# Filler products at the start of TensorE's queue, and another order and form of the routing's one-hot tiles

**Profile.** One profiled execution on the slowest core, in us unless ns is written; L12 is line 12 of the kernel. 1 busy time (PEld: TensorE's weight loads), 2 busy tenths in 40 slices (PEclk: granted clock), 3 DMA queues, 4 the chain that ended last, 5 costly groups with the idle time before them and its releaser, 6 DMA issues.

```text
span 800.6 us, 14741 instructions
## 1 busy us (share of the span) xinstructions
PE 781.9 (98%) x5244; PEld 709.3 (89%) x5245; DVE 527.2 (66%) x922; ACT 379.3 (47%) x720; POOL 143.4 (18%) x209
## 2 busy tenths in 40 slices
PE   5999999899999999999999999999999999999998
PEld 4899987699999999998888888888888888888898
DVE  6788887757454543647878888666766765676542
ACT  4777774546444454535444445332443443344232
POOL 5544441413324123100000001000200100010021
PEclk9999999799999999999999999999999999999999
DMA  9777761664533442531111111101210210120011
GB/s 217 183 206 199 199 210 53 158 200 168 187 119 117 157 143 93 198 116 31 53 39 41 41 40 61 57 21 40 79 33 27 66 55 20 40 80 20 0 40 40
DMA packets 60094, 77.02 MB, mean 96 GB/s; under 512 B 12785, under 2 KB 49678, under 8 KB 58894
## 3 DMA queue, kind: packets, MB, share of 16 engines
q1 hardware_dynamic: 55694, 65.37, 27.3%
q0 software_dynamic: 4352, 11.04, 4.4%
HBM read 66.92 MB, written 9.48 MB: 95 GB/s over the span
## 4 chain that ended last, share of the span: by engine, by line
PE 95%; ACT 2%; issue 1%; DVE 1%; DMA 1%; POOL 0%; ACTq 0%; DVEq 0%
PE sums L1184 9%; PE high_banks L1184 9%; PE sums L1125 9%; PE low_banks L1114 7%; PE scores L1114 7%; PE scores L1178 6%; PE scores L1177 6%; PE scores L1174 6%; PE low_banks L1174 5%; PE low_banks L1178 5%; PE low_banks L1177 5%; PE high_banks L1125 4%; PE scores L952 4%; PE sums L968 3%; PE high_banks L941 3%; PE sums L959 2%
## 5 line engine op out<-in xcount | busy, mean ns | idle before, releaser
L658 POOL DMA_INDIRECT out<-out_sb,placed x24 | 25.0, 1042 | 444.2 <-ACT out_sb L872 438.3
L861 ACT ACTIVATE part<-scores 128x512 f32<-128x512 f32 x72 | 43.0, 598 | 129.1 <-DVE part L1661 86.0
L1548 DVE TENSOR_TENSOR wab_lo<-wab_raw,wab_hi 128x640 fp32r<-128x640 f32 x72 | 59.0, 820 | 11.9 <-ACT wab_hi L793 11.9
L867 ACT ACTIVATE h_hi<-held 128x512 fp32r<-128x512 f32 x72 | 43.3, 626 | 48.1 <-DVE held L1657 36.3
L1670 DVE TENSOR_TENSOR h_lo<-held,h_hi 128x512 fp32r<-128x512 f32 x72 | 49.1, 685 | 18.6 <-ACT h_hi L867 18.6
L1532 DVE SCALAR_TENSOR_TENSOR h_lo<-low_banks,h_hi 128x432 fp32r<-128x432 f32 x32 | 19.3, 605 | 54.8 <-ACT h_hi L780 54.6
L793 ACT ACTIVATE wab_hi<-wab_raw 128x640 fp32r<-128x640 f32 x72 | 52.6, 732 | 1.9 <-DVE wab_raw L1543 1.9
L1174 PE MATMUL low_banks<-direct_hi,wab_hi 128*128 128x512 f32 x132 | 51.4, 390 | 0.4 <-DVE mixed_lo L1573 0.4
L1178 PE MATMUL low_banks<-direct_hi,wab_lo 128*128 128x512 f32 x132 | 51.7, 391 | 0.0
L1177 PE MATMUL low_banks<-yT_lo,wab_hi 128*128 128x512 f32 x132 | 51.6, 391 | 0.0
L861 ACT ACTIVATE part<-low_banks 128x512 f32<-128x512 f32 x36 | 21.5, 597 | 60.0 <-DVE part L1661 38.3
(11 more groups left out here) (264 smaller groups left out, 2187.7 us busy)
## 6 DMA issues: line engine op xcount, KB each, us to landing
wab_raw<-in_wab SPq DMA_DIRECT2D x36, 384.0 KB, 3.6
w_raw<-in_w SPq DMA_DIRECT2D x8, 1536.0 KB, 6.5
w_raw<-in_w SPq DMA_DIRECT2D x32, 384.0 KB, 4.5
tok<-in_tok SPq DMA_DIRECT2D x48, 192.0 KB, 3.2
qk_all<-in_chan SPq DMA_DIRECT2D x48, 192.0 KB, 3.3
xd<-xst SPq DMA_DIRECT2D x24, 192.0 KB, 1.9
wout_raw<-in_wout SPq DMA_DIRECT2D x1, 1536.0 KB, 6.5
wout_raw<-in_wout SPq DMA_DIRECT2D x1, 768.0 KB, 4.4
```

The costliest lines, as they stand in the source:

```text
L861: act.activation(to[:, :], of[:, :], ACT.Copy).then_inc(kept, 1)
L867: act.activation(h2_hi[h2_at(s)][:, :], held[home[order[s]]][:, :], ACT.Copy).then_inc(h2h, 1)
L1548: dve.tensor_tensor(wab_lo[n % 2][:, blocks, :], wab_raw[n % 2][:, 6 * part:6 * part + 5, :], wab_hi[n % 2][:, blocks, :].bitcast(fp32), A ...
```

**Starting point.**

| what | value |
|---|---|
| median of 3 runs | 802.78 us (802.0 to 802.84) |
| the profiled execution, its time and its span | 801.86 us, 800.6 us |
| TensorE busy | 781.9 us, 98% |
| chain of waits, share of TensorE | 95% |
| first attention transpose on TensorE starts | 4.65 us |
| first product of the first expert starts | 153.16 us |
| TensorE busy in 138 to 142, 142 to 146, 146 to 150, 150 to 154 us | 2.90, 2.81, 1.63, 3.76 us |
| granted clock in the same four stretches | 0.89, 0.50, 0.50, 0.83 |
| TensorE busy in 154 to 170 us | 16.00 us |

**Task.**

```python
# q, k, v, f_logit: (4, 8, 768, 48)
f = 1.0 / (1.0 + np.exp(-f_logit))
for t in range(S):
    state = f[:, :, t, :, None] * state + np.einsum('bhd,bhe->bhde', k[:, :, t], v[:, :, t])
    y[:, :, t] = np.einsum('bhd,bhde->bhe', q[:, :, t], state)
x = y.transpose(0, 2, 1, 3).reshape(3072, 384)

logits = (x / (norm(x) + 1e-6)) @ (emb / (norm(emb) + 1e-6)).T / tau      # 8 experts
expert_idx = np.argmax(logits, axis=1);  gate_w = softmax(logits)[expert_idx]
for e in range(8):
    h = np.maximum(x[mask_e] @ w1[e], 0.0)                                 # 384 -> 1024
    out[mask_e] = gate_w[mask_e, None] * (h @ w2[e])                       # 1024 -> 384

out = ((out @ w_a) * (out @ w_b)) @ w_out                                  # 384 -> 1536 -> 384
```

**Change tried.** Filler products (`keep_warm`) run ahead of the first attention transposes and behind the first two sets of exponent transposes. To that end `ones` is written first on GpSimd. In the routing the row number is now multiplied into `in_low` in the operation that makes the one-hot (for VectorE's 16 tiles), and into `in_block` only for the eight tiles that ScalarE makes. ScalarE takes its square root, with the table load that belongs to it, behind its one-hot tiles and the first part of the weights. TensorE transposes the third tile of rows ahead of the wait for the groups, and the first block of every expert group takes the products that need `x1_lo` last. The first load of source rows waits for the fourth gather.

```diff
-    BY_DVE = 17
+    BY_DVE = 16
+    row_f = sb("row_f", [P, TILES])
-    FOR_PE, FOR_DVE, SETUP = 5, 7, 16
+    FOR_WARMTH, FOR_PE, FOR_DVE, SETUP = 1, 6, 8, 16
@@ sync
+        sp_eng.wait_ge(xin_loaded[TB - 1], 16)
         for j in range(1, NT):
-            if j == 2:
-                sp_eng.wait_ge(xin_loaded[TB - 1], 16)
@@ gpsimd
+        pool.memset(ones[:, :], 1.0).then_inc(const_ready, 1)
         for i in range(2):
             pool.memset(sp[i][:, :, :, D:], 0.0).then_inc(const_ready, 1)
...
-        pool.memset(ones[:, :], 1.0).then_inc(const_ready, 1)
...
+            pool.iota(row_f[:, :].rearrange("p (c b) -> p c b", c=C), pattern=[[P, C], [C * P, B]], base=1 - MIDDLE, channel_multiplier=1,
+                      allow_small_or_imprecise_dtypes=True)
@@ scalar
-        act.wait_ge(ssq_ready, TILES)
-        act.activation(r["norm"][:, :], ssq_all[:, :], ACT.Sqrt).then_inc(norm_ready, 1)
         act.wait_ge(low_known, 1)
         for i in range(BY_DVE, TILES):
             act.activation(off[:, i - BY_DVE, :], column[:, :], ACT.Square, ...)
         act.activation(in_low[:, BY_DVE:, :], off[:, :, :], ACT.Relu, bias=1.0, scale=-1.0).then_inc(rest_ready, 1)
-        for i in range(PAIRS):
+        w1_high(0, 0)
+        act.wait_ge(ssq_ready, TILES)
+        act.activation(r["norm"][:, :], ssq_all[:, :], ACT.Sqrt).then_inc(norm_ready, 1)
+        for i in range(1, PAIRS):
             w1_high(0, i)
@@ tensor
+        def keep_warm(n, to=5):
+            for _ in range(n):
+                pe.matmul(bank[to][:, 0:P], ones[:, :], ones[:, :], start=True, stop=True)
+
+        pe.wait_ge(const_ready, FOR_WARMTH)
+        keep_warm(7, 7)
         pe.wait_ge(const_ready, FOR_PE)
...
                     exponents(m - 1, (b - 1) % B, early=first and b < 2)
+                    if first and b < 3:
+                        keep_warm(8 if b < 2 else 8, 7)
...
-        def keep_warm(n):
-            for _ in range(n):
-                pe.matmul(bank[5][:, 0:P], ident[:, :], ones[:, :], start=True, stop=True)
...
                 cols = slice(P * f, P * f + P)
+                if f == 0:
+                    for w in (w1_hi, w1_lo):
+                        for k in range(KM):
+                            pe.matmul(bank[0][:, 0:n], w[:, k, cols], x1_hi[:, k, 0:n], start=(k == 0 and w is w1_hi), stop=False)
+                    pe.wait_ge(x1l, j * TB + -(-n // P))
+                    for k in range(KM):
+                        last_op = pe.matmul(bank[0][:, 0:n], w1_hi[:, k, cols], x1_lo[:, k, 0:n], start=False, stop=(k == KM - 1))
+                    last_op.then_inc(up_done, 1)
+                    continue
...
         def group(j, n, i):
-            pe.wait_ge(x1l, j * TB + -(-n // P))
+            pe.wait_ge(x1l, j * TB + 1)
+            pe.wait_ge(x1h, j * TB + -(-n // P))
...
         keep_warm(2)
+        transpose_tile(0, 2)
         pe.wait_ge(groups_ready, 1)
-        more = pe.value_load(tiles_used[0:1, 2:3], min_val=0, max_val=NT - FULL)
         first_wide = pe.value_load(tile_wide[0:1, 0:1], min_val=0, max_val=1)
-        transpose_tile(0, 2)
         transpose_fourth(0, first_wide)
         keep_warm(3)
+        more = pe.value_load(tiles_used[0:1, 2:3], min_val=0, max_val=NT - FULL)
@@ vector
-        link(dve.tensor_tensor(hit[:, :, :], over(row(block_start[:, :]), blocks), over(col(r["start"][:, :]), blocks), ALU.is_equal))
-        dve.tensor_tensor(in_block[:, :, :], hit[:, :, :], over(col(row_no[:, :]), blocks), ALU.mult)
+        link(dve.tensor_tensor(in_block[:, :, :], over(row(block_start[:, :]), blocks), over(col(r["start"][:, :]), blocks), ALU.is_equal))
         for i in range(BY_DVE):
-            dve.tensor_scalar(in_low[:, i, :], column[:, :], r["low"][:, i:i + 1], None, ALU.is_equal).then_inc(low_ready, 1)
+            if i == 4:
+                dve.tensor_tensor(in_block[:, BY_DVE:, :], in_block[:, BY_DVE:, :], over(col(row_no[:, BY_DVE:]), [P, TILES - BY_DVE, TILES]), ALU.mult)
+            dve.tensor_scalar(in_low[:, i, :], column[:, :], r["low"][:, i:i + 1], row_f[:, i:i + 1], ALU.is_equal, ALU.mult).then_inc(low_ready, 1)
```

More of the change, by code:

```diff
@@ L179, in attention_moe_ffn @@
     in_block = sb("in_block", [P, TILES, TILES], f16)
-    hit = sb("hit", [P, TILES, TILES], f16)
     for name, shape in dict(norm=[P, TILES], inv=[P, TILES], m=[P, TILES], d=[P, TILES, E],
@@ L539, in _ @@
         pool.memset(tri[:, :], 1.0).then_inc(const_ready, 1)
-        pool.wait_ge(const_ready, 4)
+        pool.wait_ge(const_ready, 5)
         pool.affine_select(out=ident[:, :], in_=ident[:, :], compare_op=ALU.not_equal, fill=1.0, base=0,
```

**Effect.** The kernel now needs 0.65% more time.

The changed kernel takes 807.56 us in the median of four runs (806.36 to 808.3). The kernel before takes 802.5 us beside it. The ratio is 1.0065, with a 95% interval of 1.0052 to 1.0077: slower by about 5 us, or 0.65%. The profiled execution took 807.86 us, with a span of 806.6 us, 6.0 us more than before.

A forecast was written before the change was run, and what follows sets the result against it. The prediction took TensorE to bound the kernel (busy 98% of the span). Start gain 2.8 us and routing gain 1.0 us both reach the end: 802.8 - 2.8 - 1.0 = 799.0 us, range 797.2 to 801.8.

The forecast's parts named there:

- TensorE is full behind it, so both shifts reach the end: Behind start and routing: TensorE has no slack, so gains of 2.8 and 1.0 us both shorten the kernel, 802.8 to 799.0.
- The start at half clock is on the path: Until about 21 us TensorE runs at half rate in a chain with VectorE and ScalarE; full rate saves about 4.2 us.
- The fillers raise the clock: Start: seven fillers, 3.5 us, fit ahead of the first transpose at 4.65 us; later sets run at the full rate.
- a late rise: Start: allowance of a further 0.9 us off the 4.2 us saving, in case the clock rises late.
- The start gains 2.8 us: Start: 4.2 us saved at full clock, less about 0.5 us for later filler sets and 0.9 us for a late rise.
- The routing gains 1.0 us: Routing: row numbers and gathers about 1.4 us sooner, less about 0.4 us for register loads and fillers before the first expert product.
- the 0.76 us saved: Routing: one of two 0.76 us operations leaves VectorE's chain.
- The strongest way to slower: Start: clock does not rise under the fillers, key transposes slip from 9.75 to about 14.9 us, about 804.5 us; slower 0.07.

**Why the prediction was wrong.**

The forecast was 799.0 us, between 797.2 and 801.8; the kernel took 807.56 us, 5 us more than before instead of 3.8 us less. The main cause of the slower time is the place of TensorE's code. The 23 filler products of the change put 92 instructions ahead of the loop over the expert groups. After the first group, the jump over the other group size's code then goes, by an estimate of where the blocks begin, over a whole 16 KB block of instructions. That the block it lands in had not been brought in is read from two packets of code that move while TensorE waits. TensorE stands still for 4.5 us, its clock falls to half, and the next 18 passes lose 2.1 us more. Padding of 164 instructions in a branch that is not taken took the changed kernel from 807.56 to 801.21 us. With 256 instead of 164 it took 806.44 us. Padding of 92 took the kernel before, otherwise unchanged, from 802.27 to 807.65 us.

The step that failed: "TensorE is full behind it, so both shifts reach the end". The start's shift did arrive at the second group (0.76 us), and there 4.70 us of standstill and 2.06 us of low clock were added, which the prediction put at nothing. TensorE was full there before because it had no code to wait for, which no row of the old profile shows and which instructions added ahead of it can undo. The prediction costed the fillers by the time they take and not by the code they are. The Trainium skill has a rule on this. "Runtime: NRT & Kernel Launch", section "Instruction fetch mechanics", says that instructions come in blocks of 16 KiB (256 instructions), and that a taken branch to a target outside the current 2-page window forces a fetch before execution goes on. The runs agree with the block and the fetch: 16 KB packets, and a gap that comes with 92 and with 92 + 256 instructions of shift and is absent with 0 and with 256. The window of two pages doesn't fit: the loop over the groups is about 700 instructions long, more than two such blocks, and it ran on for seven more groups, both group sizes among them, with no packet in that queue (q8) from 184 to 375 us.

Step by step:

- The start at half clock is on the path: right. With the clock up, the exponents of the first chunk's last tile came at 17.9 us instead of 21.87, 3.95 us sooner; the estimate of the saving, before anything was taken off, was 4.2 us. But TensorE is not full right behind the start: it then waited twice for VectorE, and 3.24 us of the 3.95 reached the routing.
- The fillers raise the clock: right. The first seven ended at 4.40 us, ahead of the first transpose, but that still took 1.09 us; the clock rose at 7.2 us, during the second set. The key transposes came 0.53 us later than before (10.28 us against 9.75). The sum had taken off 0.5 us for this and 0.9 us for a late rise.
- The start gains 2.8 us: mis-sized, 0.86 us in the trace. The step counted all products up to the steady tiles at the full clock. TensorE idled from 12.5 to 14.0 us, waiting for the second tile's keys, and the clock fell at 14.0 us and rose again only at 20.8. With twelve more filler passes in that stretch (and the loop's code moved on by 256 instructions, so that there is no gap) the kernel took 798.5 us against 802.23, 3.7 us less.
- The routing gains 1.0 us: wrong. Without the start fillers the change took 802.12 us against 802.27, nothing that can be measured. Three terms were missed or too small. The second operation that makes `in_low`, the one-hot of a row's low part, is not free: one instruction grew from 250 to 305 ns, and its start-to-start distance from 0.168 us (2.85 us for 17) to 0.23 us (2.76 us for 12). For 16 tiles that is 1.0 us. Multiplying the row number into `in_block` for ScalarE's eight tiles took another 0.35 us. Together they eat the 0.76 us saved: VectorE's work from the first `in_block` operation to the last `in_low` grew from 4.32 to 4.72 us, and VectorE became the one that ends last. The first gather came only 0.4 us sooner by the routing's own work, not 1.4. And the first expert product came only 0.42 us sooner (152.74 us against 153.16), although the third tile's transposes came 1.3 us sooner: fillers and register loads stand between them, with 0.90 us of idle time just before the product. Which of these it waited for is not shown; the `x_lo` that the profile names was done 0.38 us earlier.
- The strongest way to slower was that the clock doesn't rise under the fillers (about 804.5 us): it did not happen. The time went over that number for a reason that was not on the list.

**What stays open.**

The second code transfer in the gap starts 3.1 us after the first, and about 2.1 us after its end; no run here shows what TensorE's sequencer, the part that reads its program, does in between. It also isn't shown which block each transfer brings. The block boundaries' numbers are an estimate; the runs show only that a shift by 92 or by 348 instructions makes the gap and one by 0 or by 256 doesn't. A shorter period that divides 256 would fit these shifts too; 256 itself rests on the size of the packets and the rule quoted above.

Single executions with no gap took up to 805.09 us, and single ones of a kernel with it only 804.5 us, without a trace that would say why. The medians and their intervals are what the comparison stands on.

**What to carry to other kernels.**

An edit that adds or removes instructions moves all the code behind it. Where a loop jumps over more than a block's worth of instructions (256 by the packets and the rule above; about 350 here), compare the step into its second round before and after: an "issue" wait there with packets in the instruction queue is the mark. Test it with padding in a branch that is never taken before the edit itself is judged. Look whether fillers for the clock cover every idle stretch up to the steady state: here one stretch of 1.4 us left open cost 2.7 of 3.7 us (801.21 us against 798.5).

**What was not expected of the hardware.**

The jump with code transfers in it cost 3.6 to 4.5 us of standstill and 1.7 to 2.1 us at the low clock, though each 16 KB packet itself takes about 1 us. Whether an idle stretch of 1.4 us drops the clock differs from one execution to the next: with the same code it fell at 14.0 us in two profiled kernels and stayed up in a third. Without fillers it rose at 21.6 us in one profiled execution and at 23.9 us in another, with the same work ahead of it. A one-hot operation of VectorE on 128 columns of f16 took 250 ns with one operation and 305 ns with a second one and a second per-row operand.
